# A long convolution's first transform by four array tiles, with strided results and one sum a chunk

## The edit

The 98 rows of a channel are stored as 49 even rows on partitions 0 to 48 and 49 odd rows on partitions 64 to 112; the 15 partitions between are cleared. For a `u` chunk each channel's matmul becomes eight: for each block, even or odd rows times the real or imaginary part of the first 49 bands, each a 49-row by 64-column stationary operand in one of the four 64x64 tiles of the array, with a moving operand of 49 columns. Even rows' results go to one bank and odd rows' to the other, written at a stride of eight elements, so that block and channel lie innermost. ScalarE copies the odd rows' bank twice to SBUF, plain and negated, and VectorE then makes all 98 bands of the chunk with one sum, even plus or minus odd, reading the even bank twice. The `r` chunks keep their matmuls, copies and sums, with 113 partitions contracted in place of 98.

The order becomes four times (four `r`, eight `u`); the `r` chunks start at number 9, since the SBUF copies of odd rows lie over `r` chunks 9 to 12. `x` and `v` are loaded in pairs of chunks by three transfers (48 even rows, 48 odd rows, the last row of both), `pos_t` is 113 rows wide for each column in place of 98, and `dft98` and `window` are padded to 128 rows. VectorE clears partitions 32 to 63 of the slots of `x` and `v` at the start, and their loads wait for that.

```diff
--- before.py
+++ after.py
+ROWS = 64 + HALF_R
+ROW_AT = np.concatenate([np.arange(HALF_R), 64 + np.arange(HALF_R)])
 ROW_ORDER = np.concatenate([np.arange(0, R, 2), np.arange(1, R, 2)])
 BANDS = np.concatenate([np.arange(HALF_R), R + np.arange(HALF_R)])
+LOAD_ORDER = np.concatenate([ROW_ORDER[:HALF_R - 1], ROW_ORDER[HALF_R:-1], ROW_ORDER[HALF_R - 1::HALF_R]])
...
-    w1_sb, window_sb = w1_and_window[:, :P], w1_and_window[:R, P:]
-    dft98_sb = carve(2 * R)[:R]
+    w1_sb, window_sb = w1_and_window[:, :P], w1_and_window[:, P:]
+    dft98_sb = carve(2 * R)
     shared = taken[0]
...
-    h_sb = carve(HID, P)[:R]
+    h_words = carve(HID, P)
+    h_sb = h_words[:ROWS]
     gt_words = gt[:].rearrange("p h b n w -> p (h b n w)")
-    x_slots = gt_words.rearrange("p (b c n) -> p b c n", b=X_SLOTS, c=CH)[:R]
-    v_slots = carve(V_SLOTS, CH, P)[:R]
+    x_slots = gt_words.rearrange("p (b c n) -> p b c n", b=X_SLOTS, c=CH)
+    v_slots = carve(V_SLOTS, CH, P)
+    x_pairs, v_pairs = (m.rearrange("p (a b) c n -> p a (b c) n", b=2) for m in (x_slots, v_slots))
     stage_1_end = taken[0]
-    pos_sb = a_u[:, :HID * R]
+    pos_sb = a_u[:, :HID * ROWS]
+    FIRST_R = 9
+    odd_sb = h_words.rearrange("p h n -> p (h n)")[:, FIRST_R * CH * P:FIRST_R * CH * P + 4 * 8 * HALF_R].rearrange(
+        "p (s a w) -> p s a w", s=2, a=2)
 
...
-    order = "u" + "ruuru" * 8 + "u" * 7
-    chunks = [(kind, order[:n].count(kind)) for n, kind in enumerate(order)]
+    order = ("r" * 4 + "u" * 8) * 4
+    chunks = [(kind, (order[:n].count(kind) + (FIRST_R if kind == "r" else 0)) % (R_CHUNKS if kind == "r" else U_CHUNKS))
...
-    units_end = place["r", R_CHUNKS - 1] + 1
+    units_end = max(place["r", j] for j in range(R_CHUNKS)) + 1
...
     def sync_program(sp):
-        def load_chunk(j):
-            at = slice(CH * j, CH * (j + 1))
-            if j >= X_SLOTS:
-                sp.wait_ge(spec_done, place["u", j - X_SLOTS] + 1)
-            sp.dma_start(x_slots[:, j % X_SLOTS], ap["x_seq"][:, at, :]).then_inc(x_loaded[j % X_SLOTS], 16)
-            wait(sp, u_ready, j - V_SLOTS + 1)
-            sp.dma_start(v_slots[:, j % V_SLOTS], ap["v_seq"][:, at, :]).then_inc(v_loaded[j % V_SLOTS], 16)
+        def load_pair(i):
+            at, x, v = slice(2 * CH * i, 2 * CH * (i + 1)), i % (X_SLOTS // 2), i % (V_SLOTS // 2)
+            if 2 * i >= X_SLOTS:
+                sp.wait_ge(spec_done, place["u", 2 * i - X_SLOTS + 1] + 1)
+            load_rows_of_pair(x_pairs[:, x], ap["x_seq"], at, x_loaded[x])
+            wait(sp, u_ready, 2 * i - V_SLOTS + 2)
+            load_rows_of_pair(v_pairs[:, v], ap["v_seq"], at, v_loaded[v])
+
+        def load_rows_of_pair(dst, src, at, loaded):
+            most = HALF_R - 1
+            for odd in range(2):
+                sp.dma_start(dst[64 * odd:64 * odd + most], src[most * odd:most * (odd + 1), at, :]).then_inc(loaded, 16)
+            sp.dma_start(dst[most:64 + HALF_R:64], src[2 * most:, at, :]).then_inc(loaded, 16)
...
-        step = HID // POS * R
+        step = HID // POS * ROWS
         for i in range(POS):
             at = slice(i * step, (i + 1) * step)
             sp.dma_start(pos_sb[:, at], ap["pos_t"][:, at]).then_inc(pos_loaded[i], 16)
-        for j in range(U_CHUNKS):
-            load_chunk(j)
+        sp.wait_ge(slots_cleared, 2)
+        for i in range(U_CHUNKS // 2):
+            load_pair(i)
...
-            x = x_slots[:, j % X_SLOTS]
-            pool.wait_ge(x_loaded[j % X_SLOTS], 16 * (j // X_SLOTS + 1))
-            pool.wait_ge(v_loaded[j % V_SLOTS], 16 * (j // V_SLOTS + 1))
-            nc.gpsimd.tensor_tensor(x, x, v_slots[:, j % V_SLOTS], ALU.mult).then_inc(u_ready, 1)
+            x = x_slots[:ROWS, j % X_SLOTS]
+            if j % 2 == 0:
+                pool.wait_ge(x_loaded[j % X_SLOTS // 2], 48 * (j // X_SLOTS + 1))
+                pool.wait_ge(v_loaded[j % V_SLOTS // 2], 48 * (j // V_SLOTS + 1))
+            nc.gpsimd.tensor_tensor(x, x, v_slots[:ROWS, j % V_SLOTS], ALU.mult).then_inc(u_ready, 1)
...
                 pe.wait_ge(copied_1, n - 2)
             if kind == "u":
                 pe.wait_ge(u_ready, j + 1)
-            for c in range(CH):
-                data = x_slots[:, j % X_SLOTS, c, :] if kind == "u" else h_sb[:, CH * j + c, :]
-                last = nc.tensor.matmul(two_banks(n % 3)[:, 256 * c:256 * c + 2 * R], data,
-                                        dft98_sb[:], start=True, stop=True)
+                for c in range(CH):
+                    for blk in range(NB):
+                        last = by_quarters(n, x_slots[:, j % X_SLOTS, c], c, blk)
+            else:
+                for c in range(CH):
+                    last = nc.tensor.matmul(two_banks(n % 3)[:, 256 * c:256 * c + 2 * R], h_sb[:, CH * j + c, :],
+                                            dft98_sb[:ROWS], start=True, stop=True)
             last.then_inc(spec_done, 1)
+
+        def by_quarters(n, data, c, blk):
+            first = CH * blk + c
+            for part in range(2):
+                for odd in range(2):
+                    rows = slice(64 * odd, 64 * odd + HALF_R)
+                    last = nc.tensor.matmul(ps[HALF[part], 2 * (n % 3) + odd, first:first + 8 * HALF_R - 7:8],
+                                            data[rows, N1 * blk:N1 * (blk + 1)], dft98_sb[rows, R * part:R * part + HALF_R],
+                                            start=True, stop=True, tile_position=(64 * odd, N1 * part))
+            return last
...
-    def stage1_part(n, blk, part):
+    def stage1_part(n, j, blk, part):
 
         src = two_banks(n % 3).rearrange("p (c w) -> p c w", w=256)[HALF[blk], :, R * part:R * (part + 1)]
-        kind, j = chunks[n]
-        out = a_u_out if kind == "u" else a_r_out
-        return src.rearrange("p c k -> p k c"), out[HALF[part], :, blk, CH * j:CH * (j + 1)]
+        return src.rearrange("p c k -> p k c"), a_r_out[HALF[part], :, blk, CH * j:CH * (j + 1)]
...
+            kind, j = chunks[n]
             act.wait_ge(spec_done, n + 1)
-            for part in range(2):
-                src, dst = stage1_part(n, 0, part)
-                last = nc.scalar.copy(dst, src)
+            if kind == "r":
+                for part in range(2):
+                    src, dst = stage1_part(n, j, 0, part)
+                    last = nc.scalar.copy(dst, src)
+            else:
+                if j >= 2:
+                    act.wait_ge(copied_1, place["u", j - 2] + 1)
+                odd_half = ps[:, 2 * (n % 3) + 1, :8 * HALF_R]
+                nc.scalar.copy(odd_sb[:, j % 2, 0], odd_half)
+                last = nc.scalar.activation(odd_sb[:, j % 2, 1], odd_half, ACT.Copy, scale=-1.0)
             last.then_inc(copied_0, 1)
...
+        def add_odd_rows(n, j):
+            out = a_u_out[:, :, :, CH * j:CH * (j + 1)].rearrange("p (a k) b c -> p a k b c", a=2)
+            even = ps[:, 2 * (n % 3), :8 * HALF_R].rearrange("p (k b c) -> p k b c", c=CH, b=NB)
+            odd = odd_sb[:, j % 2].rearrange("p a (k b c) -> p a k b c", c=CH, b=NB)
+            nc.vector.tensor_tensor(out, even.unsqueeze(1).to_broadcast([P, 2, HALF_R, NB, CH]), odd, ALU.add
+                                    ).then_inc(copied_1, 1)
+
+        nc.vector.memset(x_slots[32:64], 0.0).then_inc(slots_cleared, 1)
+        nc.vector.memset(v_slots[32:64], 0.0).then_inc(slots_cleared, 1)
         for i in range(MLP_FILLS):
             window_fill(i)
         for n, (kind, j) in enumerate(chunks):
-            dve.wait_ge(spec_done, n + 1)
+            dve.wait_ge(copied_0, n + 1)
             if kind == "r":
-                dve.wait_ge(copied_0, n + 1)
                 add_shifted_block(n, j)
             else:
-                for part in range(2):
-                    src, dst = stage1_part(n, 1, part)
-                    last = nc.vector.tensor_copy(dst, src)
-                last.then_inc(copied_1, 1)
+                add_odd_rows(n, j)
...
+def spread_rows(m, rows=ROWS):
+    spread = np.zeros((rows, *m.shape[1:]), m.dtype)
+    spread[ROW_AT] = m[ROW_ORDER]
+    return spread
+
+
 def shape_constants():
     N = NB * N1 * R
     k2, rows = BANDS, np.arange(R)
     f = np.exp(-2j * np.pi * np.outer(rows, k2 + 0.5) / (NB * R))
-    dft98 = np.concatenate([f.real, f.imag], 1)
+    dft98 = spread_rows(np.concatenate([f.real, f.imag], 1), P)
...
-    x_seq, v_seq = (m.transpose(1, 3, 0, 2).reshape(R, P, P) for m in (xp, vp))
-    pos_t = pp.transpose(0, 3, 2, 1).reshape(2 * pos_emb.shape[1], N // 2)
+    x_seq, v_seq = (m.transpose(1, 3, 0, 2).reshape(R, P, P)[LOAD_ORDER] for m in (xp, vp))
+    pos_t = spread_rows(pp.transpose(1, 0, 3, 2).reshape(R, -1)).T.reshape(2 * pos_emb.shape[1], N1 * ROWS)
```

More of the change, by code:

```diff
@@ L553, in long_convolution @@
     filt = carve(2, 2, 4 * P)
-    assert taken[0] <= shared + HID * P
+    assert taken[0] <= shared + FIRST_R * CH * P
     SUMS = 3
@@ L602, in long_convolution @@
     R_CHUNKS, U_CHUNKS = HID // CH, P // CH
-    order = "u" + "ruuru" * 8 + "u" * 7
```

(23 more changed lines are left out.)

## The program it belongs to

```python
def _attn_ref(x, v, pos_emb, w1, w2) -> np.ndarray:
    ...
    h_mlp = np.maximum(pos_emb @ w1, 0.0) @ w2
    ...
    h_filt = h_mlp * window
    u = x * v
    L = 2 * S
    Uf = np.fft.rfft(u, n=L, axis=1)
    Hf = np.fft.rfft(h_filt, n=L, axis=0)
    y = np.fft.irfft(Uf * Hf[None, :, :], n=L, axis=1)[:, :S, :]
    return (x * y).astype(np.float32)

def _moe_ref(x, w_in, w_out) -> np.ndarray:
    h = x @ w_in
    r = np.maximum(h, 0.0)
    g = r * r
    return (g @ w_out).astype(np.float32)
...
def _moe2_ref(x, w_in, w_out, alpha) -> np.ndarray:
    h = x @ w_in
    g = np.maximum(h, 0.0) + alpha * np.minimum(h, 0.0)
    return (g @ w_out).astype(np.float32)
```

## Where the time went without the edit

| | |
|---|---|
| median of 3 runs | 1361.83 us (1361.26 to 1362.54) |
| the profiled execution, its own time | 1361.73 us |
| its span in the profile | 1359.6 us |
| TensorE matmul busy | 1351.2 us, 99% of the span |
| VectorE busy | 1125.2 us, 83% |
| ScalarE busy | 1128.3 us, 83% |
| GpSimd busy | 180.1 us, 13% |
| granted TensorE clock, mean | 1.0 of full speed |

### Profiler output for the unedited kernel

The page is one execution under the profiler, slowest core; times in us unless marked ns, Lnnn a source line. Parts: engine busy times, 40 slices in busy tenths (PEclk is TensorE's granted clock), DMA queues, the critical chain, the costliest instruction groups (busy, mean ns, idle before and its releaser), DMA issues.

```text
span 1359.6 us, 20841 instructions
## 1 busy us (share of the span) xinstructions
PE 1351.2 (99%) x7391; PEld 1135.4 (84%) x7391; DVE 1125.2 (83%) x1409; ACT 1128.3 (83%) x1513; POOL 180.1 (13%) x200
## 2 busy tenths in 40 slices
PE   9999999999999999999999999999999999999999
PEld 8988888888888888888888888888888888888887
DVE  6889899568798879888888878887888878887888
ACT  3678888368888888888888888888888888888887
POOL 4547888310000000000000000000000000000000
PEclk9999999999999999999999999999999999999999
DMA  8548996620000000000000000000000000000000
GB/s 270 175 127 255 283 292 219 197 73 29 24 10 31 33 24 9 8 9 1 8 8 9 8 0 8 8 8 1 8 8 8 8 0 9 8 8 0 8 9 15
DMA packets 53551, 75.42 MB, mean 55 GB/s; under 512 B 5317, under 2 KB 37547, under 8 KB 53467
## 3 DMA queue, kind: packets, MB, share of 16 engines
q1 hardware_dynamic: 52299, 73.45, 17.0%
q10 hardware_dynamic: 1104, 0.73, 0.2%
q0 software_dynamic: 64, 0.07, 0.0%
HBM read 54.93 MB, written 19.23 MB: 55 GB/s over the span
## 4 chain that ended last, share of the span: by engine, by line
PE 95%; DVE 2%; ACT 1%; DMA 1%; issue 1%; POOL 0%; SPq 0%; ACTq 0%; DVEq 0%
PE ps L215 13%; PE ps L230 13%; PE ps L216 13%; PE ps L217 13%; PE ps L231 13%; PE ps L232 13%; PE ps L843 5%; PE ps L882 4%; PE ps L858 3%; PE ps L935 3%; PE ps L866 2%; PE ps L851 1%; PE ps L826 1%; DVE stage L431 0%; DVE g_lo L445 0%
## 5 line engine op out<-in xcount | busy, mean ns | idle before, releaser
L445 DVE TENSOR_TENSOR g_lo<-stage,g_hi 128x1024 fp32r<-128x1024 f32 (+2 forms) x196 | 234.8, 1198 | 150.1 <-ACT g_hi L340 149.5
L230 PE MATMUL ps<-g_hi,w_hi 128*128 128x512 f32 (+2 forms) x800 | 308.9, 386 | 1.1 <-DVE x_lo L421 0.7
L215 PE MATMUL ps<-x_hi,w_hi 128*128 128x512 f32 (+2 forms) x800 | 309.9, 387 | 0.0
L216 PE MATMUL ps<-x_hi,w_lo 128*128 128x512 f32 (+2 forms) x800 | 307.3, 384 | 0.0
L217 PE MATMUL ps<-x_lo,w_hi 128*128 128x512 f32 (+2 forms) x800 | 307.2, 384 | 0.0
L231 PE MATMUL ps<-g_hi,w_lo 128*128 128x512 f32 (+2 forms) x800 | 307.1, 384 | 0.0
L232 PE MATMUL ps<-g_lo,w_hi 128*128 128x512 f32 (+2 forms) x800 | 307.1, 384 | 0.0
L350 ACT ACTIVATE relu<-ps 128x1024 f32<-128x1024 f32 (+2 forms) x200 | 201.6, 1008 | 95.4 <-PE ps L217 93.0
L431 DVE SCALAR_TENSOR_TENSOR stage<-stage,alpha_sb 128x512 f32<-128x512 f32 (+2 forms) x400 | 276.5, 733 | 0.3
L383 ACT ACTIVATE stage<-ps,sign_sb 128x512 f32<-128x512 f32 (+2 forms) x400 | 250.8, 673 | 1.3 <-PE ps L217 0.3
L480 DVE TENSOR_TENSOR g_lo<-g,g_hi 128x1024 fp32r<-128x1024 f32 (+2 forms) x200 | 239.3, 1197 | 12.4 <-ACT g_hi L371 12.2
(11 more groups left out here) (71 smaller groups left out, 1277.6 us busy)
## 6 DMA issues: line engine op xcount, KB each, us to landing
g_dram<-work SPq DMA_DIRECT2D x48, 256.0 KB, 3.8
work<-dft_back SPq DMA_DIRECT2D x66, 128.0 KB, 3.8
gt<-g_dram SPq DMA_DIRECT2D x10, 784.0 KB
gt<-x_seq SPq DMA_DIRECT2D x32, 196.0 KB
work<-v_seq SPq DMA_DIRECT2D x32, 196.0 KB
work<-dft_forward SPq DMA_DIRECT2D x49, 128.0 KB, 3.7
x<-x_gate SPq DMA_DIRECT2D x16, 390.0 KB, 4.8
out_t<-x SPq DMA_DIRECT2D x23, 256.0 KB, 2.0
```

Source lines behind the costliest of these rows:

```text
L215: nc.tensor.matmul(into[:, c, :t], w_hi[k][:, at], x_hi[layer][:, :t], start=True, stop=False)
L216: nc.tensor.matmul(into[:, c, :t], w_lo[k][:, at], x_hi[layer][:, :t], start=False, stop=False)
L230: nc.tensor.matmul(acc[layer][:, :t], w_hi[k][:, at], hi[:, c], start=first, stop=False)
L445: nc.vector.tensor_tensor(lo[:, :, :t], g2[at][:, :, :t], hi[:, :, :t].bitcast(FP32), ALU.subtract).then_inc(g2_lo_ready, 1)
```

## Forecast, written ahead of the run

TensorE, busy 99%, bounded the first transform; ScalarE and VectorE would pace input chunks after: 23.4 + 33.6 + 2.7 = 59.7 us for 68.4, 8.7 less, minus 1 to 2 us for loads. Predicted 1354.5 us, range 1350 to 1377.

## On the chip

| | before | after |
|---|---|---|
| median | 1361.63 us (1361.26 to 1362.54, 4 runs) | 1390.67 us (1388.09 to 1394.27, 4 runs) |
| the profiled execution, its own time | 1361.73 us | 1390.04 us |
| its span | 1359.6 us | 1388.2 us |
| mean granted TensorE clock | 1.0 | 0.984 |
| first transform, first chunk to first step of the second | 18.90 to 87.26 us, 68.4 us | 20.57 to 114.14 us, 93.6 us |

A forecast was written before the change was run, and what follows sets the result against it.

The forecast's parts named there:

- The first chunk begins: Start of the first transform: 1.4 us more, as the first chunk now waits for all of the windowed filter.
- Four tiles give 14.6 ns a record: TensorE, input chunks: if the 29.1 ns pace belongs to the tile, four tiles start a record every 14.6 ns.
- 0.93 us a chunk, hidden behind ScalarE and VectorE: TensorE, input chunks: 64 matmul records take 0.93 us, below the 1.05 us taken for copies and sum with handovers.
- The rival that was named: TensorE needs 29.1 ns per record whatever the tile: 1.86 us an input chunk, kernel 1379 us; slower by over 0.2%: 0.34.
- sixteen filter chunks of 1.45 us: First transform: a filter chunk keeps four VectorE sums, 1.45 us in all; 16 take 23.4 us.
- ScalarE and VectorE: Input chunks: two ScalarE copies 0.96 us, one VectorE sum 0.96 us; with handovers 1.05 us a chunk, 33.6 us for 32.
- May cost a microsecond or two: Loads in the first transform: eight chunks in each 14 us or so; 1 to 2 us taken off the gain.
- The end of the transform: End of the first transform: 1.3 us more, where copies and sum follow one another.
- A gain or loss there should reach the end whole: After the first transform: nothing later is changed, so its gain or loss should reach the kernel's end whole.

## Afterwards

### Why the prediction was wrong: the array's time was right, the instructions' was left out

The prediction was 1354.5 us (1350 to 1377); 1390.67 us were measured, 29 us above the kernel before.

**Main cause.** TensorE's instructions do not arrive fast enough. An input chunk went from 8 matmul records and 8 weight loads to 64 and 64. Instructions come in packets of 256 (3583 more instructions, 14 more 16 KB packets), which is two input chunks; before, the whole first transform had 3 of them, after it has 17. With no data being loaded the bursts of TensorE followed one another after 3.5 to 4.1 us, while the array finishes the 254 instructions of one in 2.08 us; the bursts stop after 127 records, in the middle of a chunk. TensorE stood idle with "issue" for 15.9 us at the input chunks' matmuls, and for 0.3 us in the kernel before; what the falls of the clock behind these gaps add is told below. Three runs show it. With x and v loaded for 8 of 32 input chunks only, the kernel still took 1386.0 us. With the same four tiles but 32 records a chunk it took 1366.1 us, 25 us less. With one-column matmuls added to that, so that 64 records stood there again at the same columns and stride, the gaps were back and it took 1400.9 us (one run; a good part of that is half clock).

**By stretches.** The first chunk begins 1.7 us later (forecast 1.4). From there to the second transform it is 93.6 us where 68.4 were, 25.2 us more. The next steps lose 1.4 us at half clock. That makes 28.3 of the 28.6 us by which the span grew.

**"Four tiles give 14.6 ns a record": right.** A burst of 127 records of 0.25 us takes 2.08 us, (2.08 - 0.25) / 126 = 14.5 ns from start to start. The Trainium skill says in TensorEngine Tiling (Array Packing), section Key Properties, that different tiles can load weights and multiply in parallel; the trace agrees, 14.5 ns with four tiles and 29.1 ns before with two, for the same 49 columns.

**"0.93 us a chunk, hidden behind ScalarE and VectorE": the step that failed.** It counted what the array does and took for granted that the instructions are there. A run of eight input chunks takes 15.8 us (26.12 to 41.93), 2.0 us a chunk, and the next two, between filter chunks as well, take 16.5 and 17.2 us. The rival that was named, 29.1 ns for any record and 1379 us, put nearly this cost (1.86 us) on a chunk, but by a mechanism that the 14.5 ns refute; what limits at full clock is the packet, not the record. The range's upper end, 1377 us, lay below that rival's own 1379 us, though slower had a chance of 0.34. (A slip beside it: sixteen filter chunks of 1.45 us are 23.2 us, not 23.4; nothing hangs on it.) The Trainium skill describes blocks of 256 instructions in Runtime: NRT & Kernel Launch, section Instruction fetch mechanics; the packets here agree. It calls the cost of a boundary mostly hidden; here that holds before the change, at a packet each 23 us (59 in 1360 us), and not after it, with gaps of up to 2.7 us.

**The clock, not foreseen.** It was 1.0 before. After, it fell to half after idle times of TensorE and stayed there for some 44 us in four stretches, the last of which reaches 3 us into the second transform. Four filter chunks then took 7.1 to 7.4 us for 5.6, about 5 us in three rounds. For the input chunks it cost less, as the array at half clock needs 3.66 us for a burst of 127 records and bursts at full clock come no closer than 3.5 to 4.1 us. The small tiles are not the reason: with four tiles and 32 records the clock was full until TensorE waited 2.33 us for tables. How much of the 29 us the clock would cost by itself was not isolated. It can take more than the gaps themselves: with the filter chunks spread among the input chunks (1381.1 us, one run) the gaps with "issue" added up to only 4.8 us, but the clock was at half for 20 us, and three rounds of two input chunks and a filter chunk took 6.5 us each for 4.05.

**ScalarE and VectorE: right.** Copies 0.99 us and sum 0.973 us a chunk (forecast 0.96 each). With 32 records a chunk and data for eight chunks only, eight input chunks took 8.6 to 8.9 us, 1.1 us each for 1.05 forecast.

**"May cost a microsecond or two" for the data: too small.** With half the records the run with all loads took 3.3 us more than the kernel before on its chip, and the same with loads for 8 of the 32 input chunks only took 1.1 us less than before on its own chip (one run of each): some 4 us, by runs on two chips. The chain goes through two buffers of v and then through the tables queued behind them.

**The end of the transform: too small.** 1.3 us were taken, for copies and sum that follow one another; in the run with 32 records and data for eight chunks only the last twelve chunks took 4.5 to 4.7 us more than the twelve before them, with the next stage's first copies and matmuls among them and over 3 us at half clock.

**"A gain or loss there should reach the end whole": right for the loss only.** 28.3 of 28.6 us came through. But in the run with 32 records and data for eight chunks only the inverse over the rows began 4.4 us earlier (233.7 us for 238.1) and the span was only 0.8 us shorter, since TensorE then waited 2.46 us for rows, in place of 0.82, and the clock fell. This is one run.

### To carry to other kernels

When a change cuts matmuls into smaller ones, count instructions beside columns: a matmul and its weight load, twice for fp32 in this trace, 256 instructions a packet, and here 3.5 us a packet at best, 4 to 5 us more often. Where the array finished 256 instructions sooner than that for longer than one packet, it stopped in the middle of the work with "issue", and the clock fell behind it; wider moving operands that keep the tiles (32 records for 64) took 25 of 29 us back. Idle time put down to "issue", bursts of 127 records and more packets on the instruction queue are the signs to look for.

### What the runs showed of the hardware, not expected

- With the data queues empty an instruction packet began 1.1 to 1.5 us after the burst before it, and the next burst 2.4 to 2.9 us after that: 3.5 to 4.1 us for 256 instructions. In the changed kernel, with data loads running for most of the time, bursts were 3.8 to 5.2 us apart.
- Four 64x64 tiles of fp32 matmuls with 49 moving columns start one record each 14.5 ns at full clock.
- The granted clock fell to 0.5 after idle times as short as 1.44 us between bursts (75.09 to 76.52 us; with the other order of chunks after 1.39 us), and stayed there for 10.2 to 17.1 us in the first three stretches, 6.8 us in the last. The length of one idle time does not decide it: with data for eight chunks only, the clock was still full after idle times of 1.41, 1.43 and 1.71 us (55.54, 59.05 and 70.17 us).
